# A mixture-of-experts kernel: the first expert slot chosen from eight tiles and computed in fp32 during the routing

## The edit

The expert with the most tokens in the first eight tiles is found during attention tiles 8 to 10. Its first 128 tokens are gathered and its weights loaded while attention goes on. That slot's two products are plain fp32 matmuls on the unsplit weights, set between the small matmuls of the routing; the same weights are split by ScalarE and VectorE for the expert's other slots. The order of the slots is the chosen expert first, then the others by number. The parts of the gates, the table of experts and the tokens' sorted positions go from VectorE to GpSimd. The means of the value blocks are two matmuls of 256 columns in separate column groups, with 32 columns of weights each, where one matmul of 512 columns with 128 columns of weights was.

```diff
@@ TensorE: the means
-                    last = pe.matmul(bank[:, at, :], mean_w[:, t, :], v_tile[:, b * T + t, :], start=(t == 0), stop=(t == T - 1))
+                    for odd in range(2):
+                        r0 = odd * HALF + 2 * WINDOW
+                        vt = v_tile[b][:, t, :].rearrange("p (c two d) -> p c two d", two=2, d=D)[:, :, odd]
+                        last = pe.matmul(bank[r0:r0 + BLOCK, at, 0:HG * D].rearrange("p (c d) -> p c d", c=NPAIR), mean_w[:, t, :], vt,
+                                         start=(t == 0), stop=(t == T - 1), tile_position=(0, r0))
@@ TensorE: the step of a tile
+                if i == EARLY + 1:
+                    rank_first(i)
+                if i == EARLY + 2:
+                    rows_of_first(i)
...
+                if i == EARLY + 1:
+                    pe.wait_ge(s["first_placed"], 1)
+                if i == EARLY + 2:
+                    pe.wait_ge(s["first_rows_kept"], 1)
                 if more >= 1:
                     score(i + 1, 1)
...
+                if more == 0:
+                    turn_first()
                 weigh_values(i, 1)
@@ TensorE: from the last tile to the slots
+            first_hidden(0, 0)
             transpose_x(G - 1, G)
+            first_hidden(0, 1)
             pe.wait_ge(s["logits_made"], G - 1)
             logit(G - 1)
+            first_hidden(0, 2)
+            first_hidden(0, 3)
+            pe.wait_ge(s["logits_made"], G)
+            first_hidden(1, 0)
             pe.wait_ge(s["dve_step"], ONEHOT_STEP)
...
+            rank_tokens(KB7, onehot, G).then_inc(s["rank_psum"], 1)
+            first_hidden(1, 1)
+            turn_hidden(0, 0)
+            first_hidden(1, 2)
+            first_hidden(1, 3)
+            first_output(0)
+            first_output(1)
+            turn_hidden(0, 1)
+            first_output(2)
+            first_output(3)
             pe.wait_ge(s["rows_found"], 1)
             for g in range(G):
                 last = pe.matmul(bank[:, RB, 0:NSLOT], in_row[:, g, :], slot_token[:, g, :], start=(g == 0), stop=(g == G - 1))
             last.then_inc(s["rows_psum"], 1)
+            for g in range(G):
+                last = pe.matmul(bank[:, KB7, 0:NSLOT], ones_h[:, :], in_slot[:, g, :], start=(g == 0), stop=(g == G - 1))
+            last.then_inc(s["slots_psum"], 1)
+            for c in range(4, FC):
+                first_output(c)
@@ SyncE: the loads
-            load_chunk(0)
-            load_chunk(1)
-            for i in range(G - 3, G):
-                store_x(i)
-            sp.wait_ge(s["runs_made"], 1)
...
+            sp.wait_ge(s["first_chosen"], 1)
+            e = sp.value_load(e_first[0:1, 0:1], min_val=0, max_val=E - 1)
+            for p in range(4):
+                load_piece(e, None, p)
+            store_x(G - 3)
+            for p in range(4, PIECES):
                 load_piece(e, None, p)
+            store_x(G - 2)
+            load_chunk(0)
+            load_chunk(1)
+            store_x(G - 1)
+            sp.wait_ge(s["runs_made"], 1)
+            sp.wait_ge(s["table_made"], 1)
+            sp.wait_ge(s["y_psum"], 1)
@@ GpSimd
+            pool.wait_ge(s["first_rows_kept"], 1)
+            pool.wait_ge(s["x_stored"], 16 * EARLY)
+            gather_fixed(rows_first[:, 0:1], EARLY)
...
+            pool.wait_ge(s["gates_made"], 1)
+            done(g.tensor_copy(gate_part[:, :, 0], gate[:, :]))
...
+            pool.wait_ge(s["slots_found"], 1)
+            for k in range(3):
+                last = g.tensor_tensor(slot_gate[:, :, k, :], in_slot[:, :, :],
+                                       gate_part[:, :, k].unsqueeze(2).broadcast_to([P, G, NSLOT]), ALU.mult)
+            last.then_inc(s["gates_found"], 1)
             pool.wait_ge(s["rows_kept"], 1)
...
+            gather_fixed(slot_rows[:, 1:2])
...
+            g.tensor_copy(table[:, T_EXPERT, 0:E + 1], run_max[:, 0, 0, :]).then_inc(s["runs_made"], 1)
...
+            g.tensor_copy(pos_i[:, :].unsqueeze(2), rank[:, :, 0:1]).then_inc(s["routed"], 1)
+            pool.wait_ge(s["xTs_psum"], 2)
+            gather_fixed(slot_rows[:, 2:3])
             pool.wait_ge(s["routed"], 1)
             for i in range(G):
                 scatter_token(i)
...
-            with pool.Fori(2, used + 1) as j:
+            with pool.Fori(3, used + 1) as j:
@@ VectorE: the choice, in tile steps 8 to 10 (choose_first stands between two scores)
+            def choose_first():
+                dve.wait_ge(s["first_ranked"], 1)
...
+                d.tensor_copy(e_first[:, :], key_max[:, :]).then_inc(s["first_chosen"], 1)
...
+                d.tensor_reduce(place_e[:, :], mine[:, :, :], AX.X, ALU.add).then_inc(s["first_placed"], 1)
...
                 if more:
                     masked(i + 1, 0, t_next)
+                else:
+                    low_piece(0, 0)
+                if i == EARLY + 1:
+                    choose_first()
+                if i == EARLY + 2:
+                    keep_first_rows()
                 keep_side(i, 1)
@@ ScalarE: behind attention
+            split_piece(0, 0, (s["scores_psum"], 2 * G))
+            tile_step(G - 1, more=0)
+            split_piece(0, 1)
+            first_slot()
+            split_piece(0, 2)
+            keep_xT(G - 1)
+            split_piece(0, 3)
+            split_piece(0, 4)
+            first_activate(0)
```

More of the change, by code:

```diff
@@ L222, in bass_block_summary_attention__top1_moe__mish_mlp_kernel @@
         o_rows = w_raw[:, :, :, :].rearrange("p a b n -> p (a b) n")
+        N_, C_, NB_, CB_, Z_, ST_, BS_, ANY_, RUN_, RUNX_, N2_, TMP_ = range(12)
+        SEL, LT, NOT, KEY = range(4)
+        J, V = range(2)
         names = """
@@ new lines, in _, with done, sum_experts @@
+            step = [0]
+            def done(ins):
+                step[0] += 1
+                ins.then_inc(s["pool_step"], 1)
+                pool.wait_ge(s["pool_step"], step[0])
+            def sum_experts(part):
+                for half in (4, 2, 1):
+                    done(g.tensor_tensor(part(0, half), part(0, half), part(half, 2 * half), ALU.add))
+            pool.wait_ge(s["gates_made"], 1)
+            done(g.tensor_copy(gate_part[:, :, 0], gate[:, :]))
+            done(g.tensor_tensor(gate_rest[:, 0, :], gate[:, :], gate_part[:, :, 0], ALU.subtract))
@@ L660, in _, with rank_tokens, rank_first, rows_of_first @@
             pe.wait_ge(s["vside_loaded0"], 64)
+            FB = SB + 3
+            def rank_tokens(at, hot, tiles):
+                width = (tiles + 1) * E
+                pe.matmul(bank[:, at, 0:width], before[:, :], hot[:, :, :].rearrange("p g e -> p (g e)"), start=True, stop=False)
+                for g in range(tiles):
+                    last = pe.matmul(bank[:, at, (g + 1) * E:width], ones[:, :],
+                                     hot[:, g, :].unsqueeze(1).broadcast_to([P, tiles - g, E]),
+                                     start=False, stop=(g == tiles - 1))
+                return last
+            def rank_first(i):
+                pe.wait_ge(s["before_made"], 4)
+                pe.wait_ge(s["scores_made"], 2 * i + 2)
+                pe.wait_ge(s["first_found"], 1)
+                rank_tokens(FB, onehot_e, EARLY).then_inc(s["first_ranked"], 1)
+            def rows_of_first(i):
+                pe.wait_ge(s["scores_made"], 2 * i + 2)
+                pe.wait_ge(s["first_rows"], 1)
+                for g in range(EARLY):
+                    last = pe.matmul(bank[:, FB, 0:1], in_row[:, g, :], token_h[:, g:g + 1], start=(g == 0), stop=(g == EARLY - 1))
+                last.then_inc(s["first_rows_psum"], 1)
+            def turn_first():
+                pe.wait_ge(s["x_slot_loaded"], 16)
+                transposes(bank[:, TBK, :], x_slot[:, :], DC, s["xTs_psum"])
             def tile_step(i, is_first=False, more=2, m=None, keys_before=None, means_before=False):
@@ new lines, in expert_slot @@
+            def expert_slot(r, j):
+                for n in range(2):
+                    for k, (xp, wp) in enumerate(((0, 0), (1, 0), (0, 1))):
+                        if n == 0 and k == 0:
+                            pe.wait_ge(s["xTs_hi"], j + 1)
+                        if n == 0 and k == 1:
+                            pe.wait_ge(s["xTs_lo"], j)
+                        for c in range(DC):
+                            if n == 0 and k == 0:
+                                pe.wait_ge(s["e_hi"], PIECES * r + c + 1)
+                            if n == 0 and k == 2:
+                                pe.wait_ge(s["e_lo"], PIECES * r + c + 1)
+                            last = pe.matmul(bank[:, H0 + n, :], xT_slot[:, xp, c, :],
+                                             e_split[:, 0, wp, c * F + n * 512:c * F + (n + 1) * 512],
+                                             start=(c == 0 and k == 0), stop=(c == DC - 1 and k == 2))
+                    last.then_inc(s["h_psum"], 1)
+                turn_hidden(j, 0)
+                turn_y(j)
```

(119 more changed lines are left out.)

376 lines of the change are left out of this document (174 added, 202 removed).

## What the kernel has to compute

```python
# attention: B=2, H=8, S=768, D=64; window 16, blocks of 32
k_sum = k.reshape(B, H, nb, 32, D).max(axis=3)
v_sum = v.reshape(B, H, nb, 32, D).mean(axis=3)      # the "means"
scores = concat(scale * q @ k.T masked to |i-j| < 16, scale * q @ k_sum.T + log(32))
x = softmax(scores) @ concat(v, v_sum)                # as (N, 512), N = 1536
# top-1 mixture of experts: E=8, 512 -> 1024 -> 512
logits = x @ w_gate + modality_bias[modality_id]
e_idx = argmax(logits); gate_w = softmax(logits)[e_idx]
for e in range(E):
    out[e_idx == e] = gate_w * (relu(x[e_idx == e] @ w1[e]) @ w2[e])
# dense MLP: 512 -> 2048 -> 512
h = out @ w_in
result = (h * tanh(softplus(h))) @ w_out
```

## Where the time went without the edit

| | |
|---|---|
| median of 3 runs | 611.7 us (611.61 to 612.99) |
| profiled execution, its own time | 611.91 us |
| its span | 610.1 us |
| PE busy | 560.5 us (92%) |
| DVE busy | 408.4 us (67%) |
| ACT busy | 288.2 us (47%) |
| POOL busy | 61.9 us (10%) |
| chain that ended last | PE 67%, DVE 16%, ACT 6%, issue 5%, DMA 2% |

### One profiled run, no edit

The page is one execution under the profiler, slowest core; times in us unless marked ns, Lnnn a source line. Parts: engine busy times, 40 slices in busy tenths (PEclk is TensorE's granted clock), DMA queues, the critical chain, the costliest instruction groups (busy, mean ns, idle before and its releaser), DMA issues.

```text
span 610.1 us, 9145 instructions
## 1 busy us (share of the span) xinstructions
PE 560.5 (92%) x2917; PEld 461.8 (76%) x2918; DVE 408.4 (67%) x869; ACT 288.2 (47%) x570; POOL 61.9 (10%) x119
## 2 busy tenths in 40 slices
PE   5899999971689999999999999999899999999994
PEld 4587779960477888788888777778788888888883
DVE  6656555538684334633425899999987887888873
ACT  4567577734362324412214666555544444444441
POOL 6100100001630010000121000000110000200002
PEclk9789999985779999999999999999999999999998
DMA  9945312306687010100012233210010000100001
GB/s 195 191 102 103 95 35 70 122 35 225 225 161 287 17 27 24 18 17 17 17 34 69 75 99 105 81 57 0 12 59 2 1 1 0 69 0 0 0 0 69
DMA packets 57627, 41.43 MB, mean 68 GB/s; under 512 B 33408, under 2 KB 47744, under 8 KB 57600
## 3 DMA queue, kind: packets, MB, share of 16 engines
q1 hardware_dynamic: 52912, 34.23, 20.2%
q0 software_dynamic: 2464, 6.83, 3.7%
q10 hardware_dynamic: 2224, 0.04, 0.2%
HBM read 38.32 MB, written 6.30 MB: 73 GB/s over the span
## 4 chain that ended last, share of the span: by engine, by line
PE 67%; DVE 16%; ACT 6%; issue 5%; DMA 2%; SPq 2%; DVEq 1%; POOL 1%; POOLq 0%; ACTq 0%
PE bank L833 14%; PE bank L819 13%; PE bank L799 11%; PE bank L781 9%; PE bank L554 6%; PE bank L624 3%; PE bank L599 2%; DVE w_split_all L1384 2%; ACT act_l L1025 2%; DVE act_r L1371 2%; PE bank L629 2%; DVE g_split L1397 2%; DVE e_split L1283 2%; DVE act_e L1365 2%; PE bank L643 2%
## 5 line engine op out<-in xcount | busy, mean ns | idle before, releaser
L819 PE MATMUL bank<-yT,w_split_all 128*128 (+1 forms) x576 | 138.6, 390 | 0.8 <-DVE w_split_all L1384 0.8
L833 PE MATMUL bank<-w_split_all,g_split 128*128 128x512 f32 x564 | 137.3, 393 | 2.1 <-ACT w_raw L1042 1.6
L833 PEld LDWEIGHTS bank<-w_split_all,g_split 128*128 128x128 f32 x564 | 104.7, 188 | 28.8 <-ACT g_split L1035 5.1
L819 PEld LDWEIGHTS bank<-yT,w_split_all 128*128 128x128 f32 x576 | 108.0, 188 | 23.8 <-issue 1.2
L781 PE MATMUL bank<-e_split,xT_slot 128*128 128x512 f32 x312 | 75.7, 400 | 0.8 <-ACT xT_slot L969 0.8
L799 PE MATMUL bank<-e_split,hT_slot 128*128 128x512 f32 x312 | 74.8, 395 | 0.0
L1329 DVE TENSOR_SCALAR h_slot<-bank 128x512 f32<-128x512 f32 x26 | 17.7, 690 | 80.7 <-PE bank L781 80.7
L781 PEld LDWEIGHTS bank<-e_split,xT_slot 128*128 128x128 f32 x312 | 60.4, 194 | 14.1 <-issue 1.2
L1025 ACT ACTIVATE act_l<-act_e,twos 128x512 f32<-128x512 f32 x48 | 34.8, 725 | 74.0 <-DVE act_e L1365 74.0
L799 PEld LDWEIGHTS bank<-e_split,hT_slot 128*128 128x128 f32 x312 | 58.1, 190 | 11.5
L1019 ACT ACTIVATE act_e<-bank 128x512 f32<-128x512 f32 x48 | 28.6, 596 | 46.7 <-PE bank L819 46.7
(11 more groups left out here) (190 smaller groups left out, 737.3 us busy)
## 6 DMA issues: line engine op xcount, KB each, us to landing
e_raw<-in_moe_w_dram SPq DMA_DIRECT2D x32, 512.0 KB
w_raw<-in_moe_w_in_dram SPq DMA_DIRECT2D x16, 256.0 KB, 2.8
w_raw<-in_moe_w_out_dram SPq DMA_DIRECT2D x16, 256.0 KB, 3.0
k_raw<-in_k_dram SPq DMA_DIRECT2D x6, 512.0 KB, 6.1
q_raw<-in_q_dram SPq DMA_DIRECT2D x12, 256.0 KB, 3.2
v_tile<-in_v_dram SPq DMA_DIRECT2D x12, 256.0 KB, 4.7
x_store<-x_tile SPq DMA_DIRECT2D x12, 256.0 KB, 2.0
v_side<-v_tile SPq DMA_DIRECT2D x8, 80.0 KB, 3.0
```

Of the source, the lines that this page charges most:

```text
L819: last = pe.matmul(bank[:, HIDDEN_BANKS[f % 4], :], w_split(f)[:, wp, 0, c * P:(c + 1) * P], yT[:, yp, c, bass.ds(b * TB, TB)], start=(c = ...
L833: last = pe.matmul(bank[:, OUT0 + t, :], g_split[:, f % 2, gp, t * P:(t + 1) * P], w_split(f)[:, wp, 1, :], start=(f == 0 and gp == 0 and ...
```

## Expected

The prediction took attention as bound by TensorE and the routing behind it as a chain of small VectorE operations. Slot 1 starting 23 us earlier, less 6 us given back, made 17 us: 595 us, range 587 to 602.

## Measured

Faster: a run takes 2.4% less time than it did.

| | before | changed |
|---|---|---|
| median | 611.65 us | 597.27 us |
| span of the profiled execution | 610.1 us | 595.8 us |
| ratio, 95% interval | | 0.976 (0.9733 to 0.9787) |
| POOL busy | 61.9 us (10%) | 71.5 us (12%) |
| mean granted clock | 0.959 | 0.979 |

What follows compares the result with a forecast made beforehand.

Steps and rivals of the forecast that it cites:

- 6 us given back: Behind slot 1's start: 4 us at slot 3's gather behind GpSimd's queue, 2 us in slot 1 from busy VectorE.
- Slot 0's products fit in the routing's idle time and keep the clock up: In the routing: sixteen fp32 products, 14.2 us, fill the time TensorE idles and should keep its clock up.
- Slot 1 would start at 156 us: Slot 1's hidden product, after final rows, GpSimd's gate parts and the gather, starts at 156, 23 us earlier than 179.05.
- Attention was to break even: In attention: halved second means give -2.6 us; early choice on VectorE and queued stores of x cost some 3 us.
- GpSimd's parts of the gates stand ahead of it: Behind the routing: slot 1 waits for GpSimd's parts of the gates ahead of its gather; no separate size given.
- Why slot 0 had cost 24 us: the second expert's weights and the slot tables come late: Kernel before: hidden products of slots 0 and 1 start at 155.01 and 179.05 because these weights and tables come late.
- Slot 1 loses 2 us to a busy VectorE: In slot 1: VectorE is busy with low parts, tables and gates, giving back 2 us.
- about twenty small operations on GpSimd: In GpSimd's queue: these routing operations, then twelve scatters, stand ahead of slot 3's gather; 4 us together.
- The twelve scatters make slot 2 wait 4 us for slot 3's rows: In slot 2: slot 3's gather, wanted at about 175, stands behind small GpSimd operations and twelve scatters; 4 us given back.

## Looking back

### Why the prediction was right, and in which steps it was wrong

Slots are numbered from 0; slot 0 is the first to be computed. The forecast was 595 us (587 to 602): slot 1's first product 23 us earlier, and 6 us given back behind it. Measured were 597.27 us, from 27.6 us earlier and 13.4 us given back.

The main cause of the gain is that the first expert slot no longer stands, with the splitting of its weights and the waits for it, between the routing and the second slot. Its rows and weights are there before the routing ends, and its products are plain fp32 and need no split: from the rows gathered behind the routing to the second slot's first product TensorE took 25.98 us before and takes 1.47 us now, and that product starts at 151.45 us instead of 179.05.

How much of this is owed to filling the routing's idle time was measured with GpSimd's queue in a better order: slot 2's gather ahead of its small operations, slot 3's ahead of the twelve scatters and slot 4's between them, so that none came late. That kernel took 587.64 us, and with the sixteen products put behind the routing's small matmuls 594.35 us, against some 611.7 us before. So the filled gaps are worth 6.7 us, and 17.4 us are there without them. These come from the early choice, gather and loads, from the unsplit products, and from the products filling TensorE's wait for the next slot's rows; no run takes them apart. The shorter means, tried alone, changed nothing that could be told (611.30 against 611.26 us). Together that is 24.1 us; the kernel as changed loses 9.6 us of it in GpSimd's queue, which leaves, to rounding, the 14.4 us measured.

Point by point:

- *Slot 0's products fit in the routing's idle time and keep the clock up.* Right, as far as the routing goes. From the last tile's x to the small matmul for the slots' rows the routing took 12.53 us with eleven fp32 products in it, and 12.87 us with all of them put behind it. The granted clock from 131 to 141 us is 1.00, and was 0.62 before, of full speed 2.4 GHz. It did not stay up: TensorE then waited 3.02 us for the rows of slot 1, and that slot's hidden products took 7.32 us instead of 5.61. With the products behind the routing, where they cover that wait, they took 5.76 us.
- *Slot 1 would start at 156 us.* Too late by 4.6 us. 1.0 us is the step from 155.01 us, where slot 0's product had stood, to 156; 2.5 us are attention, 0.6 us the routing and 0.5 us the stretch from slot 1's rows to its product. Attention was to break even, and ended 2.47 us earlier: the second means went from 5.32 to 2.78 us as forecast, but they and the first means together bring 3.76 us when they are changed alone, so the early choice with all that belongs to it costs 1.3 us by my estimate (3.76 - 2.47) and not 3. In the routing two things nearly cancel. The gather took 3.4 us from its issue (146.54 us to TensorE's start on it at 149.98 us), where the first gather had taken 5.8 us (from 147.29 us) beside the loads of the first expert's weights, which now run during attention. But GpSimd's parts of the gates stand ahead of it, as the prediction named without a size: the slots' rows were ready at 143.14 us and the gather was issued 3.4 us later, where it had been 1.1 us (146.15 to 147.29 us).
- *Why slot 0 had cost 24 us: the second expert's weights and the slot tables come late.* Half right. The timeline of the kernel before has TensorE waiting in slot 0 for VectorE, which did tables until 161 us, was idle for 3.27 us for which the profile names no wait, then did four low parts of the first expert's own weights, then the ReLU:

```profile
164.25 4.63 DVE L1283 TENSOR_TENSOR e_split<-e_raw,e_split 128x1024 fp32r<-128x1024 f32 x4 [3.27 <-issue]
...
168.80 1.28 DVE L1329 TENSOR_SCALAR h_slot<-bank 128x512 f32<-128x512 f32 x2
...
169.54 1.11 PE L554 MATMUL bank<-ident,h_slot 128*128 128x128 f32 x4 [6.16 <-DVE h_slot L1329]
```

  TensorE waits 6.16 us there at a low clock, and none at slot 1's first product: it follows slot 0's last without a gap, so the second expert's weights had come in time for it. In the changed kernel slot 0 needs no low part at all. So the tables had their part, and no wait for the second expert's weights shows in slot 0. These are close behind, though: with the means alone changed, slot 1 waited for them and took 16.86 us instead of 13.86.
- *Slot 1 loses 2 us to a busy VectorE.* This is the step that failed. It lost 10 us (23.85 us to slot 2's start, before 13.86), and TensorE did not wait for VectorE: it waited 6.55 us for the rows of slot 2, and its clock fell to 0.5 meanwhile, so that the output products took 7.66 us instead of 5.7. I had counted about twenty small operations on GpSimd, but only ahead of slot 3's gather. They stand ahead of slot 2's, which was issued at 158.30 us, 11.8 us behind the one before. VectorE has an indirect part in this: three of them took about 1.1 us instead of 0.2 beside its low parts. With the gather ahead of them slot 1 took 14.39 us. Late issue is not all of it, as the gather also took 7.8 us to land, beside the loads of the second expert, and not the usual 3.3. By my estimate from these two, landing in 3.3 us would have left 2 of the 6.55 us of wait. The earlier place in the queue cures both, and no run took them apart.
- *The twelve scatters make slot 2 wait 4 us for slot 3's rows.* The wait was there, 1.10 us, smaller than the 4 us forecast, but only because slot 1 had lost its time already. With slot 1 repaired alone the wait was 11.27 us and the kernel 3.9 us slower (601.16 us); with the gathers of slots 3 and 4 put ahead of the scatters as well, there was no such wait and the kernel took 587.64 us. A queue's work has to be counted through to its last late consumer; the two terms are not a sum.
- *Not in the sum:* 2.06 us between slot 3 and the MLP. The new order of the experts puts a slow hand-over between two runs twice (14.46 and 14.20 us from one slot to the next, from 239.95 us), where the stretch had one of 14.03 us, and a slot elsewhere takes 12.65. This is read from the timelines; no run changed the order of the experts alone.

That the total came out within 3 us is luck: 4.6 us of gain that was not forecast stand against 7.4 us of loss that was not (13.4 instead of 6), which leaves 2.8 us. Of the two waits that GpSimd's queue made, the prediction named the one for slot 3's rows and missed the one for slot 2's.

### What to carry to other kernels

A dependent chain of small operations is a place for large independent work, if that work's inputs can be had before the chain ends; here it cost the chain nothing and held the clock up until the next wait. When work is moved to an idle engine, look at what else that engine has in its queue and put what others wait for first: here the order of GpSimd's gathers, tables and scatters was worth 9.6 us. And repair of one wait in such a queue should be judged with the next one: cured alone, the first made the kernel 3.9 us slower, as the time went into one long wait and 2.6 us of that loss were products at the low clock behind it.

### What the runs showed of the hardware

Small operations on GpSimd were stretched to about the length of a VectorE operation beside them. The timeline of the changed kernel, GpSimd and VectorE:

```profile
147.46 3.60 DVE L1332 TENSOR_TENSOR e_split<-e_raw,e_split 128x1024 fp32r<-128x1024 f32 x3
147.59 1.15 POOL L561 TENSOR_TENSOR pick<-cnt,slot_num 128x8 f32<-128x8 f32 x1
148.82 1.17 POOL L562 TENSOR_TENSOR run_max<-run_max,pick 128x72 f32<-128x72 f32 x1
...
151.90 2.35 DVE L1332 TENSOR_TENSOR e_split<-e_raw,e_split 128x1024 fp32r<-128x1024 f32 x2
151.99 1.19 POOL L567 TENSOR_TENSOR cnt<-cnt,rank_sb 128x8 f32<-128x8 f32 x1
153.26 1.06 POOL L568 TENSOR_TENSOR pick<-pick,rank_sb 128x8 f32<-128x8 f32 x1
...
155.23 0.20 POOL L570 TENSOR_TENSOR cnt<-pick 128x8 f32<-128x8 f32 x1
```

Eight elements per partition took 1.06 to 1.19 us beside VectorE's low parts (1.22 us each) and 0.20 us a little later, without them. Where the same operations came 4 us later, in the kernel with the gather of slot 2 ahead, the first and the third of these (128x8) took 0.22 us (it began just ahead of a low part) and 0.20 us, and the 128x72 one, beside low parts there too, 1.18 us. With slot 0's products behind the routing VectorE had no low part from 152 us on, and the third took 0.20 us at 152.05. Three 128x8 operations stretched by nearly 1 us each stood ahead of the late gather. The Trainium skill, GPSIMD Engine Reference, section Specifications, says that GpSimd's SBUF interfaces are shared with VectorE, with contention where a VectorE instruction has two SBUF inputs; the low parts have two, and the trace agrees with it.

A gather behind scatters lands late though the DMA engines are not full. Slot 3's gather landed 7.1 us after its issue at a DMA share of 0.46 and 35 GB/s (175.5 to 182.9 us), while the median of that gather is 3.3 us; the twelve scatters ahead of it took 8.1 us each in the median from issue to landing. The Trainium skill, DMA: Bandwidth & Descriptors, section SWDGE vs HWDGE vs iDMA, says that there is a single queue for the DMAs that GpSimd issues; that is in keeping with these rows, but no run here took the scatters away, so it is not shown to be the cause. The gather of slot 2, landing 7.8 us after its issue, ran beside the loads of 4 MB at a DMA share of 0.80 to 1.15; how much of its delay these are was not tried apart.

Two column groups run side by side: the means took 5.32 us as 12 instructions of 512 columns and 2.78 us as 24 of 256, half the time for as many columns in all. (The new ones also load 32 columns of weights instead of 128; no run changed that alone.) The Trainium skill, TensorEngine Tiling (Array Packing), section Tiling Modes, says that tiles work independently and can multiply in parallel, and the rows agree.
